# Attention and two feed-forward layers on one core: the probabilities are transposed on VectorE in place of TensorE from the second tile on

## The diff under test

From unit 16 on (the units of the second to the seventh tile's loop turns), `turn_probs` on VectorE transposes `prob` in blocks of 32x32 into `pt_turned` in SBUF, right after the normalisation and the next low part of `g`; of the twelve blocks only the eight that the mask leaves non-zero are turned, and the rest stays at the zeros that GpSimd wrote once. ScalarE makes the high part from `pt_turned`, GpSimd the low part (`lo_pt`), between its work on the values and on the keys of the unit two ahead. VectorE's `split_pt` and TensorE's `transpose_probs` remain in the first tile alone. The low parts of `g` are VectorE's before and after.

```diff
+TURNED = 2 * HEADS
+TURNS = ((0, 0), (0, 1), (1, 0), (1, 1), (1, 2), (2, 0), (2, 2), (2, 3))
+        pt_turned = at("pt_turned", 0, [P, BLOCKS, QB])
...
+            def lo_pt(u, e):
+                pool.wait_ge(pt_hi_done, pv_count(u))
+                nc.gpsimd.tensor_tensor(pt_parts[:, e, :, 1, :], pt_turned[:, :, :],
+                                        pt_parts[:, e, :, 0, :].bitcast(F32), ALU.subtract).then_inc(pt_lo_done, 1)
+
+            def tile(t, attention):
+                for c in range(HEADS):
+                    u = (t + 1) * HEADS + c
+                    more = attention == 2 or c < HEADS - 2
+                    if more:
+                        lo_v(u + 2, c + 2)
+                    lo_pt(u, c % 2)
+                    if more:
+                        pool.wait_ge(pt_lo_done, pv_count(u))
+                        lo_kq(u + 2, c + 2)
+
+            pool.wait_ge(w_lo_done, W1_UNITS)
+            nc.gpsimd.memset(pt_turned[:, :, :], 0.0).then_inc(turned_cleared, 1)
             with pool.Fori(1, TILES - 2) as t:
-                for c in range(HEADS):
-                    lo_unit((t + 1) * HEADS + (c + 2), c + 2)
-            for c in range(HEADS - 2):
-                lo_unit((TILES - 1) * HEADS + c + 2, c + 2)
+                tile(t, 2)
+            tile(TILES - 2, 1)
...
-                    if attention:
+                    if first:
                         transpose_probs(u)
-                        if attention == 2 or c < HEADS - 1:
-                            score(u + 1, (c + 1) % 2)
+                    if attention == 2 or (attention and c < HEADS - 1):
+                        score(u + 1, (c + 1) % 2)
...
-            def split_pt(u, e):
+            def split_pt(u, e, first_tile):
                 act.wait_ge(transposed, u + 1)
                 act.wait_ge(mixed, u - 1)
-                nc.scalar.activation(pt_parts[:, e, :, 0, :], pt_ps[:, 0:TOK].rearrange("p (b q) -> p b q", b=BLOCKS),
-                                     ACT.Copy).then_inc(pt_hi_done, 1)
+                src = pt_ps[:, 0:TOK].rearrange("p (b q) -> p b q", b=BLOCKS) if first_tile else pt_turned[:, :, :]
+                nc.scalar.activation(pt_parts[:, e, :, 0, :], src, ACT.Copy).then_inc(pt_hi_done, 1)
...
+            def turn_probs(u):
+                dve.wait_ge(prob_done, u + 1)
+                dve.wait_ge(pt_lo_done, pv_count(u, 1))
+                if u == TURNED:
+                    dve.wait_ge(turned_cleared, 1)
+                for chunk, keys in TURNS:
+                    q, k = slice(CHUNK * chunk, CHUNK * (chunk + 1)), slice(CHUNK * keys, CHUNK * (keys + 1))
+                    last = nc.vector.transpose(pt_turned[k, :, q], prob[q, :, k])
+                last.then_inc(transposed, 1)
...
-                    if attention:
+                    if first:
                         split_pt(u, c % 2)
...
                     lo_g(t, 2 * c + 1)
+                    if more and u + 1 >= TURNED:
+                        turn_probs(u + 1)
                     if attention and c % 2:
                         split_x_pair(u, c, x_at)
```

More of the change, by code:

```diff
@@ L210, in attention_mlp_kernel @@
         v_lo_done = sem("v_lo_done")
+        turned_cleared = sem("turned_cleared")
         pt_hi_done = sem("pt_hi_done")
@@ L1224, in tile @@
                         hi_v(u + 2, 3)
-                    split_pt(u, c % 2)
+                    split_pt(u, c % 2, first)
                     hi_g(t, 2 * c, first)
```

## The program it belongs to

```python
# attention in chunks of 32 queries; each sees 8 memory keys and its window of 16 + 32 + 8 keys
scores = scale * np.matmul(q_c, k_full.transpose(0, 1, 3, 2))
scores = scores - np.max(scores, axis=-1, keepdims=True)
a = np.exp(scores)
a = a / (np.sum(a, axis=-1, keepdims=True) + 1e-09)
out[:, :, c_start:c_end] = np.matmul(a, v_full)
# first layer, 512 -> 2048 -> 512
h = x @ w_in
g = np.maximum(h, 0.0) + alpha * np.minimum(h, 0.0)
x = g @ w_out
# second layer, 512 -> 1536 -> 512
return (x @ w_a) * (x @ w_b) @ w_out2
```

## The kernel as it stood

| what | value |
|---|---|
| time, median of 3 runs | 1150.74 us (1150.09 to 1150.9) |
| profiled execution, span | 1147.5 us |
| TensorE busy | 1142.6 us (100%), 6199 matmuls |
| VectorE busy | 830.0 us (72%) |
| ScalarE busy | 638.5 us (56%) |
| GpSimd busy | 258.1 us (22%) |
| granted TensorE clock | 9 tenths or more in all 40 slices |
| chain that ended last | PE 98%, POOL 1% |

### One profiled run, no edit

How to read it: one execution, slowest core, us unless ns; L and a number is a source line. 1 busy time by engine, 2 the same in 40 slices (tenths; PEclk the granted TensorE clock), 3 DMA queues, 4 the chain that set the end, 5 groups by cost and what they waited for, 6 DMA issues and landing times.

```text
span 1147.5 us, 18750 instructions
## 1 busy us (share of the span) xinstructions
PE 1142.6 (100%) x6199; PEld 1043.7 (91%) x6199; DVE 830.0 (72%) x1874; ACT 638.5 (56%) x1502; POOL 258.1 (22%) x236
## 2 busy tenths in 40 slices
PE   9999999999999999999999999999999999999998
PEld 7999999999999999999999888888888888888887
DVE  6887777777777777777544688999566898566675
ACT  7876556555555565555344565665444565444453
POOL 6996333333333333332045000000000000000000
PEclk9999999999999999999999999999999999999999
DMA  8353112112121121120200645667312168312054
GB/s 290 126 186 112 63 63 89 62 62 89 62 89 62 62 89 62 62 90 21 102 33 10 241 167 190 225 229 274 128 37 75 37 211 276 118 37 74 1 185 164
DMA packets 35799, 130.72 MB, mean 114 GB/s; under 512 B 3472, under 2 KB 7952, under 8 KB 33424
## 3 DMA queue, kind: packets, MB, share of 16 engines
q1 hardware_dynamic: 34528, 128.14, 32.5%
q10 hardware_dynamic: 1200, 1.70, 0.4%
HBM read 106.24 MB, written 23.59 MB: 113 GB/s over the span
## 4 chain that ended last, share of the span: by engine, by line
PE 98%; POOL 1%; DVE 0%; ACT 0%; issue 0%; DVEq 0%
PE bank L781 16%; PE bank L783 15%; PE bank L782 15%; PE bank L787 10%; PE bank L789 10%; PE bank L788 10%; PE pair_ps L787 5%; PE pair_ps L788 5%; PE pair_ps L789 5%; PE pair_ps L801 2%; PE pair_ps L872 2%; PE bank L846 2%; POOL w_first L715 0%; PE bank L809 0%; PE bank L860 0%; PE pair_ps L833 0%
## 5 line engine op out<-in xcount | busy, mean ns | idle before, releaser
L1558 DVE SCALAR_TENSOR_TENSOR g_raw<-g_neg,al,bank 128x384 f32<-128x384 f32 x128 | 78.6, 614 | 127.0 <-ACT g_neg L1185 123.9
L1185 ACT ACTIVATE g_neg<-bank 128x384 f32<-128x384 f32 x128 | 62.9, 491 | 122.4 <-PE bank L783 121.9
L788 PE MATMUL bank<-yc,ws 128*128 128x512 f32 x324 | 126.0, 389 | 0.0
L787 PE MATMUL bank<-yc,ws 128*128 128x512 f32 x324 | 126.0, 389 | 0.0
L789 PE MATMUL bank<-yc,ws 128*128 128x512 f32 x324 | 126.0, 389 | 0.0
L1155 ACT ACTIVATE prob<-prob,neg_max 96x128 f32<-96x128 f32 x220 | 85.6, 391 | 63.4 <-DVE neg_max L1499 63.3
L1363 ACT ACTIVATE p_split<-p_all 128x512 fp32r<-128x512 f32 x126 | 77.2, 630 | 53.1 <-PE bank L789 39.3
L691 POOL TENSOR_TENSOR v_parts<-u_raw,v_parts 128x256 fp32r<-128x256 f32 x53 | 40.0, 755 | 281.1 <-ACT v_parts L1125 281.1
L1193 ACT ACTIVATE g_hi<-g_raw 128x384 fp32r<-128x384 f32 x128 | 67.2, 525 | 50.0 <-DVE g_raw L1558 48.8
L1779 DVE TENSOR_TENSOR p_split<-p_all,p_split 128x512 fp32r<-128x512 f32 x126 | 85.2, 688 | 12.8 <-ACT p_split L1363 12.5
L781 PE MATMUL bank<-x_hi,w_first 128*128 (+1 forms) x256 | 86.9, 340 | 0.3 <-POOL w_first L715 0.3
(11 more groups left out here) (191 smaller groups left out, 3125.9 us busy)
## 6 DMA issues: line engine op xcount, KB each, us to landing
wo_parts<-wo_dram SPq DMA_DIRECT2D x42, 768.0 KB, 4.8
u_raw<-units SPq DMA_DIRECT2D x53, 576.0 KB, 3.6
wr<-w_ab SPq DMA_DIRECT2D x18, 1024.0 KB, 4.8
wo_dram<-wo_stage SPq DMA_DIRECT2D x14, 768.0 KB, 8.6
y_dram<-y_stage SPq DMA_DIRECT2D x6, 768.0 KB, 4.6
out<-o_stage SPq DMA_DIRECT2D x9, 512.0 KB, 4.7
y_stage<-w SPq DMA_DIRECT2D x16, 256.0 KB, 3.1
wr<-y_dram SPq DMA_DIRECT2D x8, 512.0 KB, 5.4
```

The costliest lines, as they stand in the source:

```text
L787: nc.tensor.matmul(out_ap, w_hi, m_hi, start=first, stop=False, skip_group_check=True)
L788: nc.tensor.matmul(out_ap, w_hi, m_lo, start=False, stop=False, skip_group_check=True)
L1185: nc.scalar.activation(g_neg[:, :], up_bank(first_tile, j)[:, 0:TOK], ACT.Relu, scale=-1.0).then_inc(neg_part, 1)
L1558: nc.vector.scalar_tensor_tensor(out=g_raw[:, :], in0=g_neg[:, :], scalar=al[:, j:j + 1], in1=up_bank(first_tile, j)[:, 0:TOK], op0=ALU.mu ...
```

## On the chip

The kernel now needs 0.98% more time.

The changed kernel takes 1161.5 us (median) against 1150.74 us, a ratio of 1.0098 with a 95% interval of 1.0084 to 1.0112: slower by about 1%, where 1.1% faster was forecast.

The account below looks back on a forecast made before the run. The prediction took TensorE to bound the seven tiles that run attention beside the first feed-forward layer. Taking 48 x 0.27 = 13 us off its time, with nothing added by other engines, gave 1137.8 us, range 1135.5 to 1142.

Parts of the forecast that it names:

- The gain: TensorE, units from the second tile on: four transposes fewer save 0.27 us in each of 48 units, 13 us.
- VectorE's account: VectorE per unit: loses 0.55 us, gains 2.2 us of transposes at most, becomes about 8.6 of 9.31 us, no limit.
- a late bend is repaid: VectorE's next bend: starting half a microsecond late is repaid because the 0.55 us behind it is gone.
- The strongest way to slower: VectorE: transposes of 0.55 us make its unit 10.75 us and it the limit, about 1207 us; chance of slower 0.07.
- The worry that the mix would wait for GpSimd's low part of the probabilities: GpSimd: its low part takes about 1.0 us; the mix waiting for it comes some 2.5 us after the hand-over.

## Afterwards

### Why the prediction was wrong

**What happened.** The change moved the limit from TensorE to VectorE. Taking the four transposes out of TensorE's unit gives what was hoped, and a little more; the eight transposes on VectorE, 2.50 us per unit, cost more than that, and the largest piece of it is an order: they were put ahead of the low part of x, for which the next tile's first `up` waits. The changed kernel took 1161.1 us; with nothing changed but the low part of x ahead of the transposes it took 1149.6 us, the same as the kernel before within 0.1%. So 11.5 us, as much as the whole measured loss, hang on that order.

**The gain, 0.27 us of TensorE's time in each of 48 units, 13 us: right, slightly small.** With half of the transposes left out and the low part of x ahead of them, TensorE had no waits in these units; each took 9.26 us from score to score in place of 9.59, and the kernel 1133.8 us against 1149.7. The gain is 0.33 us a unit and 16 us in all. The 0.27 us between the start of the transposes and that of the scores did not hold all that they cost: the scores behind them took 0.53 us until the next matmul started, and 0.47 us once the transposes were gone.

**VectorE's account, wrong.** The prediction took 0.55 us of work off VectorE, added 2.2 us of transposes, came to about 8.6 us of work in a unit of 9.31 and concluded that VectorE is no limit. This is the step that failed, in three ways.

- It looked at one wait, that of the next bend (VectorE's step that makes `g` from h), and took it that a late bend is repaid. Another wait stands in the same place: at the end of each tile the low part of x, the attention's output, follows. The trace of the changed kernel has TensorE idle 2.15 us there for `x_lo`, 12.9 us in six tiles; at three of the six the granted clock fell to 0.5 (1.2 GHz) for about 3.4 us. Both are gone with the low part of x ahead of the transposes: the granted clock stays at 1.0 there.
- It counted only VectorE's own work. The low part of the probabilities on GpSimd pushed GpSimd's 64x384 operation behind it, into the time of VectorE's low part of `g`, which then took 1.03 us in place of 0.55 in about half of the cases once the low part of x stood ahead. When GpSimd also made the low parts of keys and queries first, with nothing taken off any engine, VectorE's operation went back to 0.56 us and the kernel from 1149.6 to 1144.3 us. The page "SBUF — State Buffer" of the Trainium skill, section "SBUF: two separate sides", says that a VectorE operation with two SBUF inputs and a GpSimd operation that reads SBUF share ports that the one that starts first locks for its whole length. The trace agrees: the low part of `g` issued at 166.12 us ended at 167.15, 0.42 us after GpSimd's operation ended at 166.73.
- It compared a sum of work with a unit, and left out what VectorE waits for. The eight transposes took 2.50 us and not 2.2; they follow each other at 0.31 us, their full 0.30 us and no overlap, where the 96x128 operations that served as the price overlap and follow at 0.21. But that alone is not it: with the low part of x ahead and GpSimd making the low parts of keys and queries first, VectorE is busy 93.2 of 100 us, about 8.8 us per unit, still under TensorE's 9.26. What counts is a chain that closes on itself: VectorE waits for the mix (TensorE's multiplication of the probabilities with the values), works without a pause from its result to the maximum over the next unit's scores (sum, bend, normalise, low part of `g`, in every second unit that of x, transposes, bend, maximum), and the next mix waits for that maximum. With eight transposes and the low part of x ahead, 29 of 47 mixes started late and within 0.15 us of the end of that maximum; with four, and in the kernel before, none did. The time was 1149.6 against 1133.8 us.

**The sums.** From the 1133.8 us with half of the transposes and no wait of TensorE: 10.5 us for what the second four of VectorE's transposes still cost with both orders changed in this way, 5.3 us for waiting behind GpSimd and 11.5 us for the order at the end of a tile, together 27.3 us, lead to the 1161.1 us of the changed kernel. Against TensorE's gain of 16 us that leaves the 11 us by which it is slower. The 10.5 us are put down to that chain by the trace: with both orders changed 24 of 29 late mixes still start right after VectorE's maximum, and five after GpSimd's low part of the probabilities. How the 10.5 us divide between these two was not measured. (The run with half of the transposes has GpSimd's work in the order of the changed kernel; no mix was late there, so the other order had nothing to give back.)

**The strongest way to slower** was named as VectorE becoming the limit, which is the right engine, but it was tied to transposes of 0.55 us and priced at 1207 us; 0.30 us were enough. The worry that the mix would wait for GpSimd's low part of the probabilities was rightly set aside for the changed kernel: with a quarter of that work it took 1159.9 us.

### What to carry to other kernels

Before work goes to an engine with slack on average, list everything that stands behind the new place in that engine's order, in every kind of turn (here the last unit of a tile), and who waits for it; a result that another engine needs first goes ahead of work that is needed half a unit later. Count in the sum what the engine loses by waiting inside the unit and behind its neighbour: with a busy share of 93% to 97% VectorE was already the limit here. And when work is handed to GpSimd, look which VectorE operations its later operations now fall on.

### What the runs showed of the hardware

VectorE's transpose of 32 partitions by 128 float32 numbers takes 0.30 us, and eight in a row 2.50 us. The Trainium skill gives 311 ns for VectorE in the table of "VectorE: DVE Perf Modes", section "The three transpose paths", for a 128x128 tile in bf16; the shape and type here are others, and 301 ns is what was measured. Of six waits of TensorE of 2.1 to 2.2 us in the trace of the changed kernel, three came with about 3.4 us at a granted clock of 0.5 and three with none; the slow stretch cost about 1.5 us on top of the wait, so one such wait can cost more than its length.
